# An attention stage in 64-token steps of both batches, ahead of a two-part MLP

### What is the reference?

```python
def _attn_ref(q, k, v, i_gate, f_gate, o_gate):       # B, H, S, D = 2, 8, 768, 40
    for t in range(S):
        m_new = np.maximum(f_gate[:, :, t] + m, i_gate[:, :, t])
        f_stab = np.exp(f_gate[:, :, t] + m - m_new)
        i_stab = np.exp(i_gate[:, :, t] - m_new)
        C = f_stab * C + i_stab * outer(v_t, k_t)      # per batch and head, 40 x 40
        n = f_stab * n + i_stab * k_t
        denom = np.maximum(np.abs(n . q_t), 1.0)
        y[:, :, t] = sigmoid(o_gate_t) * (C q_t) / denom

x = y.transpose(0, 2, 1, 3).reshape(B * S, H * D)
xn = x / np.sqrt(np.mean(x * x, -1, keepdims=True) + 1e-06) * rms_g
g = xn @ w_gate
x = (g * sigmoid(g) * (xn @ w_val)) @ w_out            # first MLP
return (sigmoid(x @ w2_gate) * (x @ w2_val)) @ w2_out  # second MLP
```

### What does the change do?

A step is now 64 tokens of both batches, with the 128 partitions holding two batches of 64 tokens and x ordered by step, batch and token, and all eight heads are handled at once. One exponent product of 512 columns serves a step. q, k and the state of the two batches stand at partitions 0 and 64, and q and v of the other batch are zeros (eight memsets at the start, on both buffers of each), so that a product over all rows gives one batch; each product writes 64 (or 40) of the 128 output partitions. The split, stacking and rounding of q, k and the state is gone, and all of these products are plain fp32. k, not v, is weighted for the state sum, by the last column of the exponentials. The gate columns come from small plain products of the log rows, with the exponential taken from their result. The MLP units are as before; ten steps are spread among them, each over three of them.

```diff
-L = P
+L = P // B
 CH = S // L
-NT = B * CH
...
+PARTS = [(0, 2), (2, 4), (4, CH)]
+READY = 2
...
+SCORES_AT = dict(zip([0, 2, 7, 9, 11, 14, 17, 20, 23, 26], range(READY, CH)))
+OUTPUTS_AT = {u + 1: c for u, c in SCORES_AT.items()}
+TURNS_AT = {u + 2: c for u, c in SCORES_AT.items()}
...
+        q_of = lambda c, b: qk[c % 2][0:QR, 2 * b]
+        k_of = lambda c: qk[c % 2][0:QR, 1]
+        v_of = lambda c, b: kv[c % 2][:, V_AT[b]:V_AT[b] + H * DV].rearrange("p (h d) -> p h d", h=H)
+        kt_of = lambda c: kv[c % 2][:, K_AT:K_AT + DM].rearrange("p (h d) -> p h d", h=H)
+
...
+        def load_qk(eng, c):
+
+            n = L if c < 2 else D
+            need(eng, att_out, c - 1)
+            eng.dma_start(qk[c % 2][0:n, 0:2], qk1[c, 0, 0:n]).then_inc(qk_in[c % 2], 16)
+            eng.dma_start(qk[c % 2][L:QR, 1:3], qk1[c, 1, 0:D]).then_inc(qk_in[c % 2], 16)
+
+        def load_kv(eng, c):
+            need(eng, att_out, c - 1)
+            need(eng, st_done, min(c - 1, CH - 1))
+            eng.dma_start(kv[c % 2][0:L, 0:K_AT + DM], kv1[c, 0]).then_inc(kv_in[c % 2], 16)
+            eng.dma_start(kv[c % 2][L:P, K_AT:], kv1[c, 1]).then_inc(kv_in[c % 2], 16)
...
-            def spread_qk(j):
-                for part, (q, k) in enumerate(((0, 2), (0, 3), (1, 2))):
-                    sp.dma_start(st[D * part:D * part + D].bitcast(F32),
-                                 qk_parts[mine, q:k + 1:k - q].bitcast(F32)).then_inc(spread_in[j % 4], 16)
...
-            def spread_state(t):
-                sp.wait_ge(s_rounded, t + 1)
-                sp.dma_start(s_st[b][2 * D:D3].bitcast(F32), s_st[b][0:D].bitcast(F32)).then_inc(s_dup[b], 16)
-                sp.wait_ge(s_stacked, t + 1)
-                sp.dma_start(s_st[b][D:2 * D].bitcast(F32), s_lo[b][:].bitcast(F32)).then_inc(s_dup[b], 16)
...
-            def split_qk(m):
-                nc.gpsimd.tensor_tensor(qk_lo[0:n], qk_raw[0:n], qk_hi[0:n].bitcast(F32),
-                                        ALU.subtract).then_inc(qk_split, 1)
...
+            def weigh_k(c):
+
+                pool.wait_ge(exp_done, c + 1)
+                pool.wait_ge(kv_in[c % 2], 32 * (c // 2 + 1))
+                need(pool, st_done, c)
+                nc.gpsimd.tensor_tensor(kw[:], kt_of(c), decay[c % 2][:, :, L - 1:L].broadcast_to([P, H, D]),
+                                        ALU.mult).then_inc(kw_done, 1)
...
-            def round_qk(m):
-                nc.scalar.activation(qk_hi[0:n], qk_raw[0:n], ACT.Copy).then_inc(qk_rounded, 1)
...
-            def round_state(t):
-                nc.scalar.activation(s_st[t % B][0:D], state[t % B][:], ACT.Copy).then_inc(s_rounded, 1)
...
-            def stack_state(t):
-                nc.vector.tensor_tensor(s_lo[t % B][:], state[t % B][:], s_st[t % B][0:D].bitcast(F32),
-                                        ALU.subtract).then_inc(s_stacked, 1)
...
+            def weigh_scores(c):
+                dve.wait_ge(s_done, c + 1)
+                dve.wait_ge(exp_done, c + 1)
+                need(dve, att_out, c - 1)
+                nc.vector.tensor_tensor(prob[c % 2][:], s_ps(c)[:].rearrange("p (h s) -> p h s", h=H),
+                                        decay[c % 2][:], ALU.mult).then_inc(p_done, 1)
...
+            nc.vector.memset(qk[0][L:P, 0], 0.0).then_inc(zeroed, 1)
+            nc.vector.memset(qk[0][0:L, 2], 0.0).then_inc(zeroed, 1)
+            nc.vector.memset(kv[0][L:P, 0:K_AT], 0.0).then_inc(zeroed, 1)
+            nc.vector.memset(kv[0][0:L, V_AT[1]:], 0.0).then_inc(zeroed, 1)
+            nc.vector.memset(qk[1][L:P, 0], 0.0).then_inc(zeroed, 1)
+            nc.vector.memset(qk[1][0:L, 2], 0.0).then_inc(zeroed, 1)
+            nc.vector.memset(kv[1][0:L, V_AT[1]:], 0.0).then_inc(zeroed, 1)
+            nc.vector.memset(kv[1][L:P, 0:K_AT], 0.0).then_inc(zeroed, 1)
...
-            def exponents(j):
-                for m in range(2):
-                    cols = slice(HALF_L * m, HALF_L * m + HALF_L)
-                    mm = pe.matmul(out[:, :, cols], lhs[:, c, m], rhs[j % 2][:, :, cols], start=True, stop=True)
-                mm.then_inc(arg_done, 1)
...
+            def exponents(c):
+                pe.matmul(arg_ps(c)[:], lhs[:, c].rearrange("p b s -> p (b s)"),
+                          rhs[c % 2][:].rearrange("p h s -> p (h s)"), start=True, stop=True).then_inc(arg_done, 1)
...
-            def scores(j):
-                for h in range(HG):
-                    mm = pe.matmul(s_ps(j)[:, L * h:L * h + L], st[:, 1, h], st[:, 0, h], start=True, stop=True)
...
+            def scores(c):
+                pe.wait_ge(qk_in[c % 2], 32 * (c // 2 + 1))
+                if c >= READY:
+                    pe.wait_ge(exp_done, c + 1)
+                for h in range(H):
+                    for b in range(B):
+                        mm = pe.matmul(s_ps(c)[L * b:L * b + L, L * h:L * h + L], k_of(c)[:, h], q_of(c, b)[:, h],
+                                       start=True, stop=True)
                 mm.then_inc(s_done, 1)
...
-            def outputs(j):
-                for h in range(HG):
-                    mm = pe.matmul(pv_ps[:, DV * h:DV * h + DV], prob[g][:, h], v_sb[t % 2][:, HG * g + h],
-                                   start=True, stop=True)
-                if t >= B:
-                    pe.wait_ge(s_dup[t % B], 32 * (t // B))
-                    for h in range(HG):
-                        at = DV * (HG + h)
-                        mm = pe.matmul(pv_ps[:, at:at + DV], qk_st[j % 4][:, 0, h], s_st[t % B][:, HG * g + h],
...
+            def outputs(c):
+
+                pe.wait_ge(p_done, c + 1)
+                pe.wait_ge(kv_in[c % 2], 32 * (c // 2 + 1))
+                need(pe, comb_done, c)
+                if c > 0:
+                    pe.wait_ge(cols_done, part_of(c) + 1)
+                for h in range(H):
+                    for b in range(B):
+                        mm = pe.matmul(own_ps(c)[L * b:L * b + L, DV * h:DV * h + DV], prob[c % 2][:, h],
+                                       v_of(c, b)[:, h], start=True, stop=True)
+                if c > 0:
+                    pe.wait_ge(state_done, c)
+                    need(pe, xlo_done, c if c > READY else 0)
+                    for h in range(H):
+                        for b in range(B):
+                            mm = pe.matmul(past_ps[L * b:L * b + L, DV * h:DV * h + DV], q_of(c, b)[:, h],
+                                           state[:, h], start=True, stop=True)
+                mm.then_inc(att_out, 1)
+
+            def state_sums(c):
+
+                pe.wait_ge(kw_done, c + 1)
+                need(pe, state_done, c)
+                for h in range(H):
+                    for b in range(B):
+                        mm = pe.matmul(st_ps[L * b:L * b + D, DV * h:DV * h + DV], kw[:, h], v_of(c, b)[:, h],
                                        start=True, stop=True)
                 mm.then_inc(st_done, 1)
...
             for u in range(UNITS):
-                slot = HALF_AT.get(u, -1)
-                t, g = slot // 2, slot % 2
                 gate_products(u)
-                if 0 <= slot < HALVES:
-                    exponents(slot)
-                if FIRST < slot <= HALVES:
-                    outputs(slot - 1)
-                if u in HALF_AT and g == 0 and t <= NT - B:
-                    state_sums(t - 1)
+                if u in SCORES_AT:
+                    exponents(SCORES_AT[u])
+                if u in OUTPUTS_AT:
+                    outputs(OUTPUTS_AT[u])
+                    if OUTPUTS_AT[u] < CH - 1:
+                        state_sums(OUTPUTS_AT[u])
                 value_products(u)
-                if 0 <= slot < HALVES:
-                    scores(slot)
-                if u == 4:
-                    pe.wait_ge(state_done, updated(t - 1))
+                if u in SCORES_AT:
+                    scores(SCORES_AT[u])
+                if u == 3:
                     turn_gates(2)
                 if u > 0:
                     result_products(u - 1)
-                if slot in TURNS:
-                    turn_x(TURNS[slot])
+                if u in TURNS_AT:
+                    turn_x(TURNS_AT[u])
             result_products(UNITS - 1)
...
+    qT, kT = columns(q), columns(k)
+    qk1 = np.zeros((CH, B, L, 2, H, L), np.float32)
+    qk1[:, 0, 0:D, 0], qk1[:, 0, 0:D, 1] = qT[:, 0], kT[:, 0]
+    qk1[:, 1, 0:D, 0], qk1[:, 1, 0:D, 1] = kT[:, 1], qT[:, 1]
+    v1 = np.zeros((CH, B, L, H, DV), np.float32)
+    v1[..., :D] = chunks(v)
     v1[..., D] = 1.0
+    v1 = v1.reshape(CH, B, L, H * DV)
+    k1 = chunks(k).reshape(CH, B, L, DM)
+    kv1 = np.stack([np.concatenate([v1[:, 0], k1[:, 0]], axis=2), np.concatenate([k1[:, 1], v1[:, 1]], axis=2)], axis=1)
 
     def gate_value(wg, wv):
```

More of the change, by code:

```diff
@@ L20 @@
 B, H, S, D = 2, 8, 768, 40
-L = P
+L = P // B
 CH = S // L
-NT = B * CH
-HG = H // 2
-D3 = 3 * D
+BH = B * H
+GATES = 2 * BH
+ROWS = 2 * GATES
 DV = D + 2
@@ L49, with part_of, r_chunks, c_chunks @@
```

(140 more changed lines are left out.)

826 lines of the change are left out of this document (299 added, 527 removed).

### What did one profiled run look like?

One profiled execution on the slowest core, in us unless ns is written; L12 is line 12 of the kernel. 1 busy time (PEld: TensorE's weight loads), 2 busy tenths in 40 slices (PEclk: granted clock), 3 DMA queues, 4 the chain that ended last, 5 costly groups with the idle time before them and its releaser, 6 DMA issues.

```text
span 528.4 us, 7165 instructions
## 1 busy us (share of the span) xinstructions
PE 497.8 (94%) x2575; PEld 414.7 (78%) x2577; DVE 254.8 (48%) x497; ACT 195.7 (37%) x399; POOL 90.1 (17%) x105
## 2 busy tenths in 40 slices
PE   7978739988999999999999999999999999999996
PEld 4738738988988878888888888888888888888884
DVE  4558984767885565453455455322332222323222
ACT  3544543445554353231554356312221222222212
POOL 3357652425462310000000000000000000000000
PEclk8576966999999999999999999999999999999999
DMA  8238852293844230000022320000000000010001
GB/s 207 77 118 229 218 143 89 87 249 106 228 116 135 89 106 2 1 0 0 14 84 86 123 90 30 1 0 0 1 36 15 0 2 0 21 31 0 1 0 51
DMA packets 20149, 36.78 MB, mean 70 GB/s; under 512 B 2610, under 2 KB 11026, under 8 KB 20114
## 3 DMA queue, kind: packets, MB, share of 16 engines
q1 hardware_dynamic: 19666, 36.05, 24.1%
q10 hardware_dynamic: 448, 0.27, 0.3%
HBM read 23.44 MB, written 1.97 MB: 48 GB/s over the span
## 4 chain that ended last, share of the span: by engine, by line
PE 78%; DMA 6%; SPq 5%; issue 3%; POOL 3%; DVE 3%; ACT 2%; POOLq 0%; ACTq 0%; DVEq 0%
PE bank L1179 47%; PE bank L1231 6%; PE bank L1233 6%; PE bank L1232 6%; SPq L271 3%; PE bank L1133 3%; PE bank L1240 3%; PE bank L1239 3%; DMA qk_st<-qk_parts 2%; POOL qk_parts L414 2%; DMA qk_early<-qk 1%; DMA qk_raw<-qk 1%; PE bank L1139 1%; DMA gv_raw<-wgv 1%; PE bank L1104 1%
## 5 line engine op out<-in xcount | busy, mean ns | idle before, releaser
L1179 PE MATMUL bank<-x_hi,gv_split 128*128 128x512 f32 (+1 forms) x790 | 250.1, 385 | 3.5 <-DVE hid L939 2.2
L1179 PE MATMUL bank<-x_lo,gv_split 128*128 128x512 f32 (+1 forms) x474 | 179.1, 380 | 0.0
L1179 PEld LDWEIGHTS bank<-x_hi,gv_split 128*128 128x128 f32 x790 | 148.3, 193 | 33.2 <-issue 3.9
L1179 PEld LDWEIGHTS bank<-x_lo,gv_split 128*128 128x128 f32 x474 | 91.6, 193 | 16.4
L952 DVE TENSOR_TENSOR hid<-hid,bank 128x512 f32<-128x512 f32 x48 | 33.0, 687 | 137.5 <-PE bank L1179 137.5
L605 ACT ACTIVATE hid_hi<-hid 128x512 fp32r<-128x512 f32 (+1 forms) x79 | 46.8, 592 | 128.5 <-DVE hid L952 93.5
L598 ACT ACTIVATE hid<-bank 128x512 f32<-128x512 f32 (+1 forms) x79 | 43.9, 556 | 110.8 <-PE bank L1179 110.8
L959 DVE TENSOR_TENSOR hid_lo<-hid,hid_hi 128x512 fp32r<-128x512 f32 (+1 forms) x79 | 56.3, 713 | 44.6 <-ACT hid_hi L605 44.1
L1231 PE MATMUL bank<-hid_hi,wo_split 128*128 128x512 f32 (+1 forms) x158 | 60.4, 382 | 3.2 <-DVE hid_lo L959 3.2
L1233 PE MATMUL bank<-hid_hi,wo_split 128*128 128x512 f32 (+1 forms) x158 | 58.9, 373 | 0.0
L1232 PE MATMUL bank<-hid_lo,wo_split 128*128 128x512 f32 (+1 forms) x158 | 58.8, 372 | 0.0
(11 more groups left out here) (113 smaller groups left out, 489.0 us busy)
## 6 DMA issues: line engine op xcount, KB each, us to landing
qk_st<-qk_parts SPq DMA_DIRECT2D x60, 160.0 KB
gv_raw<-wgv SPq DMA_DIRECT2D x24, 384.0 KB, 4.5
wo_raw<-wo SPq DMA_DIRECT2D x24, 160.0 KB, 4.0
qk_raw<-qk SPq DMA_DIRECT2D x6, 480.0 KB, 6.3
v_sb<-v SPq DMA_DIRECT2D x12, 168.0 KB, 5.5
gate<-og SPq DMA_DIRECT2D x12, 160.0 KB, 5.3
k_sb<-k SPq DMA_DIRECT2D x10, 160.0 KB, 4.1
outT<-y_out SPq DMA_DIRECT2D x6, 256.0 KB, 2.0
```

The lines of the kernel that those rows point to most:

```text
L1179: mm = pe.matmul(ps[:, 0:size], lhs, rhs, start=(i == 0), stop=(i == len(passes) - 1))
```

### How long did it take before?

| quantity | before |
|---|---|
| time, median of 3 runs | 531.48 us (528.15 to 533.75) |
| profiled execution, span | 528.4 us |
| TensorE matmul (PE) busy | 497.8 us, 94%, 2575 instructions |
| VectorE (DVE) busy | 254.8 us, 48% |
| ScalarE (ACT) busy | 195.7 us, 37% |
| GpSimd (POOL) busy | 90.1 us, 17% |
| granted TensorE clock, tenths, slices of 13.2 us | 8576966999 and then 9 to the end |
| DMA issues, stacking of q and k (qk_st<-qk_parts) | 60, 160 KB each |

### What was expected?

TensorE was taken to bound the kernel from about 100 us to the end; 531 - 20 - 10 + 15 = 516 us, 8 times in 10 between 498 and 536 us.

### Did it help?

Change in run time: -4.9%.

With the change the kernel takes 504.17 us (median of 4 runs, 503.05 to 506.3) against 532.01 us for the kernel before, timed in turn with it (528.15 to 533.75): the ratio is 0.9512 with a 95% interval of 0.9458 to 0.9566, so it is 27.8 us faster. The profiled executions differ by 27.5 us (528.4 and 500.9 us).

A forecast was written before the change was run, and what follows sets the result against it.

The forecast's parts named there:

- TensorE's added work: Ten new steps' plain fp32 products add 19 to 37 us to TensorE's saturated queue; 15 us taken as added.
- an overlap that the early scores hinted at: Early scores, 0.119 us a record in the slow opening, suggest products on separate parts of the array overlap somewhat.
- The loss given back: Between 40 and 100 us, some 20 of 25 us lost to waits and low clock return; another 10 us elsewhere.
- The cause named for that loss: Between 40 and 100 us, waits run through GpSimd's splitting of q and k and 60 stacking DMAs, all removed.
- The other side: 64-column products don't overlap, costing 0.06 us a record or more; early loss half kept by VectorE's weight splitting: 548 us.

### Why was the prediction right, and which of its terms were wrong?

The prediction was 516 us in a range of 498 to 536, faster by over 1% with a chance of 0.72. Measured was 504.2 us. The direction and the range held, and the likeliest time was 12 us too high. That it came so near is luck in part: by the two profiled executions the time given back was put 14 us too high (30 us for 15.8) and the time added to TensorE 27 us too high (15 us more for 11.7 us less), and these errors point opposite ways.

**The main cause.** The change swaps split fp32r operands for plain fp32 products, and keeps them cheap by letting neighbours work on different halves of the array. TensorE's work at full clock (its busy time without what the low clock costs it) fell by 11.7 us and its time lost to idling and to the low clock by 15.8 us (48.9 to 33.1), which is the 27.5 us between the two profiled executions. Of the work, 6 us are the ten steps, 2.1 us are fewer filler products, and 3 to 5 us are MLP units that run faster for a cause that stays open. The pairing is what the gain hangs on, and this is shown: with the order of the small products alone changed, so that neighbours write the same half of the output partitions, the kernel took 529.0 us, 24.9 us more than 504.2, with 26.4 us more work and the same time lost (33.0 us), and a record took 35 to 58 ns instead of 19 to 34. With plain products in the old 128-token tiles, where no neighbours write different halves, it took 536.6 us, 1.3% slower than before. The change as made is 32.5 us faster than plain products alone.

**TensorE's added work: the term that failed.** The prediction added 15 us to TensorE. It took 46 ns a record for 40 stationary columns and an estimate of 60 ns for 64, which gave 19 to 37 us, and took off a few us for an overlap that the early scores hinted at, and for the exponents. Without pairing that estimate was good: 35 to 58 ns were measured and 26.4 us more work than with it. With pairing a record takes 19 to 34 ns, so a step costs 3.9 us where a tile of as many rows cost 4.5 us, and the ten steps save 6 us instead of adding any. The hint was in the profile ahead of the change: 16 records of the early scores, on two separate row parts, took 1.90 us, 119 ns each, at a mean granted clock of 0.56, and eight records of the outputs a few us later, all at 1.2 GHz (0.50), took 1.56 us, 195 ns each. With the clock taken out that is a factor of 1.5, though between products of other shapes; unpaired products of the early scores' own shape, in the kernel with plain products in 128-token tiles, took 135 ns a record at full clock, a factor of 2. The prediction read the first number only, and gave it a few us, where a factor of 1.5 would have brought its 59 to 77 us for the ten steps to 39 to 51, against the 40 us that they replace. It had also left out the fewer filler products (2.1 us) and the faster MLP units, which no row of before could show.

**The loss given back: right in kind, too large in size.** The prediction had 20 of the 25 us lost between 40 and 100 us given back, and 10 more elsewhere. Measured were 12 us in that stretch and 15.8 us in all. Nearly all of it is clock: 22.8 us lost at the low clock became 9.0, while idle time went only from 26.1 to 24.1 us.

**The cause named for that loss was too narrow.** The prediction put it down to the splitting on GpSimd and the stacking DMAs, since the chain of waits ran through them. With the rounding, splitting and stacking of q, k and the state all left out after a first pass, and the same products, the old kernel took 523.2 us: 7.8 us faster, 8.5 us less lost. With the loads, rounding and splits of q and k alone left out it took 523.2 us as well, and with the stacking DMAs alone left out 528.6 us. When one wait goes, others of the same stretch stand behind it: in the kernel without the chain TensorE still stood idle for 7.0 us ahead of its exponent products there, 2.9 us of it for GpSimd.

**What remains.** Of the 15.8 us some 7 us are not the chain. Moving the steps of the new kernel back to the old places cost 2.8 us by the medians, within its uncertainty, and moving the old kernel's halves later made it 6 us slower, so the places explain little. The rest, 4 to 7 us, should come from the coarser steps, which give VectorE and ScalarE fewer instructions (440 and 370 instead of 497 and 399); that is argued, not shown by a run of its own. It is not the opening: up to 40 us the old kernel without the chain and the new kernel lose the same 16.4 us, and between 40 and 100 us they lose 22.1 and 12.9 us.

**The other side** that the prediction named was products that do not overlap, with half of the early loss kept, for 548 us. The kernel with the products batch by batch is the first of these two conditions. It took 529.0 us: its work was 14.7 us more than before, and 15.9 us less were lost even so.

### What carries over to other kernels?

Price small products by what stands next to them: two products with 64 or fewer stationary columns that write different halves of the output partitions ran 1.7 to 1.8 times faster than in an order where neighbours shared a half, and the order of two loops decides it. A precision trick such as split operands has to be priced with its whole upkeep, but dropping it pays only if the plain products that follow are cheap: drop it and count TensorE's work at full clock, not only the waits. And take the chain of waits as the name of the wait that came last, not as the sum that comes back without it: here leaving out the whole chain of splitting and stacking gave 8 us of a loss of 49.

### What did the runs show of the hardware that was not expected?

**The clock fell out of a gap-free stretch.** In the kernel with plain products in 128-token tiles, TensorE was busy without a gap in the records from 50 to 59 us, and between 59 and 60 us the granted clock fell to half with TensorE still busy. The windows view of it:

```profile
50.00:54.00 4.00, 4.00 (x42) 3.65 (x42) 2.62 (x6) 1.10 (x3) 3.32 (x5) 1.00 0.49 129
54.00:58.00 4.00, 4.00 (x35) 3.90 (x34) 3.86 (x11) 4.00 (x10) 1.93 (x3) 1.00 0.31 94
58.00:62.00 4.00, 4.00 (x23) 3.65 (x22) 3.90 (x10) 1.85 (x6) 2.24 (x3) 0.67 0.68 200
62.00:66.00 4.00, 2.31 (x17) 2.14 (x16) 3.57 (x8) 3.15 (x9) 0.03 (x1) 0.90 0.20 68
66.00:70.00 4.00, 4.00 (x30) 3.83 (x30) 1.11 (x4) 0.60 (x1) 0.76 (x2) 0.52 0.00 0
70.00:74.00 4.00, 4.00 (x22) 3.69 (x20) 0.42 (x1) 1.14 (x4) 1.95 (x3) 0.50 0.42 125
```

In the kernel after, a hole with 0.46 us busy in 2 us (70 to 72 us) left the clock at full. The Trainium skill, page "TensorE: Matmul & The Clock Gate", in its table of the two states, has the low one as that of an idle engine; the row from 54 to 58 us does not fit that alone, and the measurement decides. A busy share in the profile is therefore no promise of the full clock, and what tipped it here stays open.

**VectorE and GpSimd stretched each other.** Two subtractions of the weight split on VectorE (L915, both inputs in SBUF) took 3.96 us in the kernel before while GpSimd worked without a pause, and the same pair 0.87 us ten us later, where GpSimd began an operation (L440) inside it. That operation then took 1.28 us, against 0.32 us for the same one at 48 us. The timeline of before:

```profile
47.99 0.32 POOL L440 TENSOR_TENSOR wo_split<-wo_raw,wo_split 128x64 fp32r<-128x64 f32 x1 [1.05 <-ACT wo_split L590]
...
52.56 3.96 DVE L915 SCALAR_TENSOR_TENSOR gv_split<-gv_raw,gain_col,gv_split 128x256 fp32r<-128x256 f32 x2 [0.33 <-ACT w_tail L583]
56.45 0.94 DVE L918 SCALAR_TENSOR_TENSOR gv_split<-gv_raw,gain_col,w_tail 128x256 fp32r<-128x256 f32 x1
...
63.08 0.87 DVE L915 SCALAR_TENSOR_TENSOR gv_split<-gv_raw,gain_col,gv_split 128x256 fp32r<-128x256 f32 x2
63.24 1.28 POOL L440 TENSOR_TENSOR wo_split<-wo_raw,wo_split 128x64 fp32r<-128x64 f32 x1 [2.35 <-ACT wo_split L590]
```

The Trainium skill, page "SBUF — State Buffer", section "Who interferes with whom", says that an operation of VectorE with both inputs in SBUF contends with GpSimd's reads; these rows agree, though no run was made to show it alone. Its price here is small all the same: seven long GpSimd operations put back into the new kernel cost 2.8 us by the medians.

**The untouched MLP units run 0.7 to 2.2% faster.** Far behind the attention, 24 units in a row take 133.44 us in every kernel with the old code and 132.48 us in every kernel with the new (5.56 and 5.52 us a unit), with TensorE busy throughout and the same products. Up to the end of the first MLP, at about 300 us, a unit of the new code takes only 5.44 us. Over the last 47 units, from the end of the attention on, that is 261.3 us with the old code and 258.4 us with the new, 2.9 us of the 27.5. The timelines show that neighbouring starts of 512-column products stand 0.225 to 0.238 us apart, by group of products, and that the groups with the shorter step differ between the two. Placement of the operands in SBUF differs too, but nothing was tried that tells whether that is why.
